# Three small reorderings around an attention stage and the first feed-forward block, on one core

## The edit

There are three moves, and no work is added or taken away. ScalarE copies the first chunk of the first projection out of PSUM before four of the first pair's high parts instead of behind them, and the second chunk before the third T matrix's high part instead of behind it. VectorE makes the last three T differences before the low parts of the first pair's operands instead of behind them. TensorE waits for a new unit's queries and scaled keys at the end of the double in front of it, between that double's transposes and its product with the values, instead of immediately before the unit's first scores.

```diff
@@ ScalarE
             x_pair_high(PAIRED[0], 1)
             row_exponential(0, 5)
             w1_sum_high(0)
+            y_copy(0, 0)
             for n in range(2, STEPS):
                 x_pair_high(PAIRED[0], n)
             row_square(0, 5)
-            y_copy(0, 0)
             w1_sum_high(1)
+            y_copy(0, 1)
             w1_sum_high(2)
-            y_copy(0, 1)
             w1_sum_high(3)
             y_copy(0, 2)
             y_copy(0, 3)
@@ VectorE
             row_top(PLAIN - 1, h_ps)
             w1_sum(0)
             row_solu(PLAIN - 1, h_ps)
+            for n in range(1, 4):
+                w1_sum(n)
             for n in range(STEPS):
                 x_pair_low(PAIRED[0], n)
-            for n in range(1, 4):
-                w1_sum(n)
@@ TensorE, scores(tile)
                     elif t == KT:
                         pe.wait_ge(q_in[pair], 32)
                         pe.wait_ge(k_scaled, pair + 3)
-                elif t == 0:
-                    pe.wait_ge(q_in[slot], 32 * (pair // 4 + 1))
-                    pe.wait_ge(k_scaled, pair + 3)
                 wait(pe, kept_made, tile - 1)
@@ TensorE, the loop over doubles, behind the transposes
                 if LAG_T // 2 <= v < LAG_T // 2 + LAG_V - 3:
                     keep_clock(6)
+                if v % PT == PT - 1 and 2 * (v + 1) < TILES:
+
+                    for pair in (2 * (v // PT) + 2, 2 * (v // PT) + 3):
+                        pe.wait_ge(q_in[pair % 4], 32 * (pair // 4 + 1))
+                        pe.wait_ge(k_scaled, pair + 3)
                 six, chunk = divmod(v - LAG_T // 2 - LAG_V + 3, 3)
                 if 0 <= six < SIXES:
                     values(six, chunk)
```

## The program it belongs to

```python
# attention, for 4 x 8 heads of 576 x 64
scores = q @ k.T / 8
scores = where(scores >= max(scores) - tau, scores, -1e9)
attn = exp(scores - max(scores)); attn /= sum(attn) + 1e-9
x = heads_joined(attn @ v)                      # 2304 x 512
# first block
h = x @ w_in                                    # 512 -> 1024
solu = h * softmax(h)
ln = (solu - mean(solu)) / sqrt(var(solu) + 1e-6) * g_ln
y = ln @ w_out                                  # 1024 -> 512
# second block
g = softplus(y @ w_in2)                         # 512 -> 2048
out = g @ w_out2                                # 2048 -> 512
```

## The kernel as it stood

| what | value |
|---|---|
| median of 3 executions | 865.04 us (864.88 to 865.36) |
| the profiled execution | 865.02 us, span 863.3 us |
| PE busy | 851.0 us (99%) |
| DVE busy | 661.5 us (77%) |
| ACT busy | 587.0 us (68%) |
| POOL busy | 402.2 us (47%) |
| share of PE in the chain that ended last | 88% |
| granted TensorE clock, mean | 1.0 of full speed |

### Its profile

One profiled execution on the slowest core, in us unless ns is written; L12 is line 12 of the kernel. 1 busy time (PEld: TensorE's weight loads), 2 busy tenths in 40 slices (PEclk: granted clock), 3 DMA queues, 4 the chain that ended last, 5 costly groups with the idle time before them and its releaser, 6 DMA issues.

```text
span 863.3 us, 17224 instructions
## 1 busy us (share of the span) xinstructions
PE 851.0 (99%) x6353; PEld 716.0 (83%) x6353; DVE 661.5 (77%) x1273; ACT 587.0 (68%) x1092; POOL 402.2 (47%) x544
## 2 busy tenths in 40 slices
PE   7999999999999999999999999999999999999998
PEld 5667676676677988989899999999999999999996
DVE  7999999999936856646674978668768768768975
ACT  4888998888876655635573766676666667666664
POOL 4666888667626766635521333333333333333331
PEclk9999999999999999999999999999999999999999
DMA  6813441343001120000035101001000000000001
GB/s 165 230 42 82 100 103 38 84 111 126 3 2 50 49 74 1 1 2 1 1 98 169 52 1 38 1 1 38 0 1 17 22 1 1 36 0 1 36 0 37
DMA packets 30814, 39.16 MB, mean 45 GB/s; under 512 B 4752, under 2 KB 18448, under 8 KB 30736
## 3 DMA queue, kind: packets, MB, share of 16 engines
q1 hardware_dynamic: 30352, 37.99, 15.8%
q10 hardware_dynamic: 384, 0.16, 0.1%
HBM read 33.43 MB, written 4.72 MB: 44 GB/s over the span
## 4 chain that ended last, share of the span: by engine, by line
PE 88%; DVE 5%; POOL 3%; issue 3%; ACT 1%; DMA 0%; DVEq 0%; POOLq 0%; ACTq 0%
PE m_ps L1510 23%; PE f_ps L1652 23%; PE y_all L1533 10%; PE s_ps L1421 9%; PE o_ps L1467 8%; PE h_ps L1560 6%; PE t_ps L1437 3%; PE h_ps L1389 3%; DVE ntop L1108 2%; DVE kept L1118 1%; PE s_ps L1416 1%; POOL w_sum_lo L669 1%; PE lt_ps L1547 1%; POOL thresh L566 1%; POOL w_lo L550 1%
## 5 line engine op out<-in xcount | busy, mean ns | idle before, releaser
L688 POOL TENSOR_TENSOR w_lo<-w_rest,w_hi 128x512 fp32r<-128x512 f32 x82 | 107.0, 1305 | 247.3 <-ACT w_hi L871 247.3
L1510 PE MATMUL m_ps<-y_hi,w 128*128 128x384 f32 x768 | 211.8, 337 | 0.0
L1510 PEld LDWEIGHTS m_ps<-y_hi,w 128*128 128x128 f32 x768 | 140.3, 188 | 3.9
L748 ACT ACTIVATE expd<-s_ps,ntop 128x576 f32<-128x576 f32 x144 | 106.2, 742 | 39.3 <-DVE ntop L1108 37.6
L1510 PE MATMUL m_ps<-y_lo,w 128*128 128x384 f32 x384 | 129.0, 336 | 0.0
L871 ACT CAST w_hi<-w_rest 128x512 fp32r<-128x512 f32 x82 | 51.0, 622 | 107.2 <-PE f_ps L1652 103.9
L1118 DVE SCALAR_TENSOR_TENSOR kept<-s_ps,thresh,expd 128x576 f32<-128x576 f32 x144 | 112.8, 816 | 3.1 <-POOL thresh L566 0.6
L1108 DVE TENSOR_REDUCE ntop<-s_ps 128x1 f32<-128x576 f32 x144 | 107.4, 757 | 8.3 <-PE s_ps L1421 2.1
L1316 DVE SCALAR_TENSOR_TENSOR g<-u,z 128x384 f32<-128x384 f32 x96 | 53.6, 558 | 77.7 <-ACT u L887 77.7
L1652 PE MATMUL f_ps<-w_hi,g_lo 128*128 128x512 f32 x282 | 111.5, 395 | 0.0
L1652 PE MATMUL f_ps<-w_hi,g_hi 128*128 128x512 f32 x282 | 110.8, 393 | 0.0
(11 more groups left out here) (156 smaller groups left out, 1743.0 us busy)
## 6 DMA issues: line engine op xcount, KB each, us to landing
q_sb<-q_t SPq DMA_DIRECT2D x28, 288.0 KB, 4.9
v_sb<-v_main SPq DMA_DIRECT2D x16, 256.0 KB, 3.1
stage<-w_in SPq DMA_DIRECT2D x8, 512.0 KB, 5.1
stage<-w_in SPq DMA_DIRECT2D x16, 256.0 KB, 3.1
out<-o_sb SPq DMA_DIRECT2D x5, 768.0 KB, 3.5
w_rest<-w_out SPq DMA_DIRECT2D x7, 512.0 KB, 5.6
k_sb<-k_t SPq DMA_DIRECT2D x21, 144.0 KB, 4.6
stage<-w_out SPq DMA_DIRECT2D x4, 512.0 KB, 5.5
```

The costliest lines, as they stand in the source:

```text
L688: nc.gpsimd.tensor_tensor(w4[1][n % 2], w4_rows(n % F2, 1)[:, 0, :], f32(w4[0][n % 2]), ALU.subtract).then_inc(w4lo_made, 1)
L748: nc.scalar.activation(expd[:, tile % 2, :].rearrange("p (a b) -> p a b", a=2), s_ps[tile % 2][:, :, 0:HALF], ACT.Exp, bias=ntop[:, tile % ...
L1510: last = nc.tensor.matmul(m_ps[n % 4][:, 0:GC], w[n % F2][:, k, :], y[odd][:, k, :], start=(k == 0 and m == 0), stop=(k == C - 1 and m == 2))
```

## On the chip

Run time stayed within half a per cent, down by 0.2%.

The changed kernel took 863.64 us (median; 862.99 to 864.77) where the kernel before, in runs between them, took 865.38 us (864.59 to 866.43): a ratio of 0.998 with a 95% interval of 0.9974 to 0.9986, 1.74 us less. The profiled execution took 863.58 us with a span of 861.8 us, against 863.3 us before. The granted clock is 1.0 in both.

A forecast was written before the change was run, and what follows sets the result against it. TensorE, busy for 99% of the span, was taken as the bound, with only its few gaps to win. From 865.04 us, -0.5 at the boundaries and +0.3 at the gap gave about 864.8 us, within 863.6 to 865.8.

The forecast's parts named there:

- two kinds of them: TensorE's few gaps: waits at seven unit boundaries, and 0.87 us waiting for GpSimd's last plain normalised row.
- The boundaries: Seven unit boundaries, 1.4 us VectorE idle in all: moving TensorE's waits returns a third to a half, 0.5 us.
- exclude each other and to alternate: At the transition each GpSimd low part, 2.4 us free, alternates with a VectorE operation, pushing operands' low parts to about 309 us.
- The gap: TensorE's 0.87 us wait before the last plain row's transposes: between 0.87 us won and 1 us lost, likeliest +0.3 us.
- The scene that was forecast: VectorE's low part of the transposed row ends at about 310.3 us, where TensorE wanted it at 309.05.
- The earlier copies: ScalarE's copies in the first projection: moving them frees nothing, as TensorE shows no gap there.
- The sum: Whole kernel: 865.04 - 0.5 + 0.3, about 864.8 us.
- the term of the gap: The +0.3 us entered for TensorE's wait before the last plain row's transposes.
- The range: Whole kernel: 863.6 to 865.8 us around the predicted 864.8 us.
- the case that had been given a chance of 0.09: Whole kernel: faster by over 0.2%, chance 0.09.
- The feared other side: First pair's products also wait for their operands' late low parts: 2 us more, 866.8 us; no chance of its own given.

## Looking back

### Why the prediction held in its range and missed in its likeliest case

The main cause of the 1.74 us: the projection's copies and the T differences moved together close one gap of TensorE ahead of the last plain row's transposes (-1.09 us), and the waits moved away from the first scores of a unit return about 0.1 us at each of seven boundaries (-0.68 us). The gap closes because GpSimd gets the T differences, and so its start, 2.9 us earlier; the moved copies keep a new wait of 0.83 us from opening in the projection. Nothing else in TensorE's sequence moved but the start-up.

- **TensorE has only its gaps to give, and the change touches two kinds of them.** Right. Outside the start-up, the seven boundaries and the transposes of the last plain row, no start of the 6,353 matmuls shifted by more than 0.04 us against its neighbours.
- **The boundaries were forecast to return 0.5 us.** Right in mechanism, low by 0.2 us: with the waits moved alone, the starts gain 0.69 us over the seven boundaries, 0.09 to 0.10 at each. The forecast took a third to a half of the 0.2 us of idle time at each; it was a half. That the price is that of the wait instructions, not of a late load, is shown by adding two long satisfied waits in front of each tile's scores in 63 doubles of the changed kernel: each double took 0.075 us more, and the kernel 869.12 us. VectorE's keep (the operation that keeps what lies over the threshold), TensorE's scores and VectorE's maximum follow each other there, so each added piece of issue is on the path; in the new place, ahead of the values product, TensorE waits for VectorE's keep afterwards anyway (its weight loads for the scores stand idle 0.43 us there).
- **VectorE and GpSimd were said to exclude each other and to alternate.** Right, and the rows after show it: the low parts of the operands, 0.36 to 0.41 us each in the open, took 5.17 us for the first two and 2.62 us for the third, as each had to wait for one of GpSimd's subtractions, and the T difference at 294.87 took 3.43 us. The Trainium skill, "SBUF — State Buffer", section "SBUF: two separate sides", calls the pair of ports that the two engines share an exclusive lock, held for the whole instruction, where the loser fully blocks. The trace agrees: the T difference ends 1.1 us (its own 1.2 us at most) behind GpSimd's low part at 293.82 + 3.40 = 297.22.
- **The gap was forecast to move to VectorE rather than to close, +0.3 us as the likeliest.** This step failed; the gap closed whole. GpSimd did start 2.9 us earlier, as forecast (up to 3), and the kind of stalls was right, but the ends were not: the normalised row was put near 309.5 and was ready at 308.35; the seven operands' low parts were put at about 309 and the last ended at 307.27, four of them behind GpSimd's last subtraction and unhindered in 1.4 us; the row's low part was put at 310.3 and ended at 308.40. Each was 1.2 to 1.9 us too late (of which 0.4 us because all ran that much earlier after the start-up and the boundaries). What the forecast had too large is what the alternation costs GpSimd: of an earlier start of up to 3 us it left 1.0 at the end of the normalised row (310.48 before, 309.5 forecast), and 2.1 of the 2.9 us were left, as the four subtractions took 11.8 us together where they had taken 11.4. With GpSimd's subtractions over at 305.65 us, VectorE was free sooner too. The margin that decided was 0.22 us. That it was so narrow is shown by one more 1.2 us operation on VectorE at this place: TensorE then waits 0.90 us for the row's low part and loses 0.97 us. The scene that was forecast is the next limit, not the present one.
- **The earlier copies were said to free nothing, as TensorE shows no gap in the projection.** This step failed as well. Moved alone the copies do nothing (865.47 us, the 0.87 us gap in place). But the T differences moved alone hardly win either (865.81 us, where the kernel before took 865.42 in the same runs; 0.27 us won by the starts): there the difference at 293.58 holds up GpSimd's last operand sum, 1.72 us instead of 0.92, ScalarE's high part of it comes late, and the copy behind that lets TensorE's third chunk of the projection wait, 0.83 us by the starts. The copies pay for the differences' side effect. A gap absent in the kernel before was read as a gap that could not come, and there the third chunk started only 0.15 us behind the copy that it needed.
- **The sum.** Forecast: -0.5 + 0.3 = -0.2 us. Measured in the trace: -0.68 - 1.09 = -1.77 us. Of this miss of 1.6 us, 1.4 lie in the term of the gap and 0.2 in that of the boundaries.
- **The range.** Its lower end, 863.6 us, was about the case with the gap won in full (865.04 - 0.5 - 0.87 = 863.67), and the median of 863.64 lies just above it. That it does is luck: the forecast started from 865.04 us for the kernel before, the median of three executions; the measured gain of 1.74 us taken from that would be 863.30, outside the range, and it is inside because the kernel before took 865.38 us in the later runs. The gain of 0.2% also stands on the border of the case that had been given a chance of 0.09.
- **The feared other side.** Products of the first pair waiting for their operands' low parts did not come. The first two products, from 304.22 us on, need two low parts, ready by 303.39; the third, at 307.13, needs four, and the fourth of them ended at 305.85 + 0.41 = 306.26, 0.87 us ahead.

### What to carry to other kernels

When two reorderings come together, look at what each does to the other's neighbours: here one removes a wait at the end of a chain and makes a new one at its beginning, and the other, worthless by itself, takes that one away. Semaphore waits belong where the engine has slack, even if they are always satisfied: two in front of each of a double's two tiles, where a loop through VectorE waits for them, cost 0.075 to 0.1 us a double here. Where a forecast hangs on which of two events comes last and they are under a microsecond apart, both outcomes deserve similar chances. An engine that shows no wait may still have next to no slack: look how long ago what it needs was ready. Subtracting the starts of the same instructions in two traces finds effects that the times alone cannot resolve.

### What the runs showed of the hardware that was not expected

The start of the kernel varies by more than either part of the change is worth. Up to 280 us the kernel with only the T differences moved is the kernel before, and yet its matmuls started 1.55 us later at 19 us. The changed kernel stands at +0.27 there, the one with only the copies moved at -0.24, with only the waits moved at +0.94, and with waits in every double at +1.04 us. The same eight matmuls on the identity took 1.09 us in the kernel before and 1.77 us in the one with the differences moved. First the kernel before:

```profile
9.14 0.76 PE L1421 MATMUL s_ps<-k_sb,q_sb 64*128 64x288 f32 x4
9.83 1.09 PE L1476 MATMUL o_ps<-ident 128*128 128x128 f32 x8
```

```profile
6.22 1.33 PE L1421 MATMUL s_ps<-k_sb,q_sb 64*128 64x288 f32 x4 [0.59 <-DVE q_sb L1095]
...
11.39 1.77 PE L1476 MATMUL o_ps<-ident 128*128 128x128 f32 x8
13.14 0.76 PE L1421 MATMUL s_ps<-k_sb,q_sb 64*128 64x288 f32 x4
```

In each trace the same forms of matmul run at two durations, and change over once: four scores from 1.33 to 0.76 us, a single matmul on the identity from 0.42 to 0.27 us. The change-over stands at 6.8 us in the kernel before and at 12.8 in the one with the differences moved; in the others it lies between 4.1 and 10.4. At exactly these points the trace's record of the TensorE clock begins, at 1.0. For the time ahead of it the trace has no record, and the 1.00 that the profile prints there is therefore no reading. So the likely reason is that TensorE runs at the lower of its two levels (1.2 and 2.4 GHz) up to there, though no record shows that level, and what sets the moment stays open. It is not the whole difference: the changed kernel changes over as early as 4.8 us and still stands at +0.27, with a wait of 0.88 us for the loaded queries in front of its scores at 6.15 us, where the matmuls of the kernel before show no idle time.

The executions of the kernel before spread over as much (864.5 to 866.45 us). That is why the kernels with one part of the change gave intervals of about plus or minus 0.1% that span zero. In the traces the steps of one part agree to 0.02 us, while over all of attention the same code drifts by 0.05 to 0.08 us from one trace to the next.
